# Linear attention's sums over tokens: one product of 128 rows and 130 columns against two of 64 rows and 65 columns

**Profile.** The page is one execution under the profiler, slowest core; times in us unless marked ns, Lnnn a source line. Parts: engine busy times, 40 slices in busy tenths (PEclk is TensorE's granted clock), DMA queues, the critical chain, the costliest instruction groups (busy, mean ns, idle before and its releaser), DMA issues.

```text
span 767.5 us, 15037 instructions
## 1 busy us (share of the span) xinstructions
PE 753.8 (98%) x5326; PEld 675.1 (88%) x5327; DVE 343.2 (45%) x885; ACT 316.7 (41%) x699; POOL 346.1 (45%) x288
## 2 busy tenths in 40 slices
PE   8999999999999999999999999999999999999996
PEld 7888888888888888888888888999999999999996
DVE  6788877211123444244334446773862332332231
ACT  4898889333242322322242222454324325325220
POOL 6888892354222222222233222268627627528421
PEclk9999999999999999999999999999999999999999
DMA  9788871110050000200020000450173613521111
GB/s 336 283 283 303 322 262 32 42 42 27 1 204 16 1 1 0 109 0 0 0 83 27 1 1 0 168 194 28 32 261 106 197 56 123 163 61 31 31 62 33
DMA packets 26602, 75.30 MB, mean 98 GB/s; under 512 B 3248, under 2 KB 4656, under 8 KB 26432
## 3 DMA queue, kind: packets, MB, share of 16 engines
q1 hardware_dynamic: 22864, 64.13, 23.4%
q0 software_dynamic: 3264, 10.03, 4.4%
q10 hardware_dynamic: 432, 0.59, 0.2%
HBM read 61.11 MB, written 13.63 MB: 97 GB/s over the span
## 4 chain that ended last, share of the span: by engine, by line
PE 90%; DVE 4%; ACT 4%; issue 1%; POOL 0%; POOLq 0%; ACTq 0%; DVEq 0%
PE pj L854 24%; PE nm L1066 13%; PE pj L1523 8%; PE kv L1066 6%; PE tr L1066 6%; PE kv L1567 6%; PE nm L1567 6%; PE nm L1523 5%; PE kv L351 4%; PE pj L334 4%; PE nm L414 1%; PE pj L1580 1%; ACT qfT L482 1%; PE tr L1519 1%; DVE raw L1000 1%
## 5 line engine op out<-in xcount | busy, mean ns | idle before, releaser
L1039 POOL TENSOR_TENSOR gl<-sg,gh 128x512 fp32r<-128x512 f32 (+1 forms) x80 | 94.8, 1186 | 285.3 <-ACT gh L876 285.3
L870 DVE TENSOR_TENSOR sg<-pj,sg 128x512 f32<-128x512 f32 (+1 forms) x80 | 51.0, 637 | 210.6 <-ACT sg L863 210.6
L863 ACT ACTIVATE sg<-pj 128x512 f32<-128x512 f32 (+1 forms) x80 | 44.4, 555 | 140.3 <-PE pj L854 140.2
L854 PE MATMUL pj<-xh,win_h 128*128 128x512 f32 x256 | 100.0, 391 | 0.0
L854 PE MATMUL pj<-xh,win_l 128*128 128x512 f32 x256 | 99.6, 389 | 0.0
L854 PE MATMUL pj<-xl,win_h 128*128 128x512 f32 x256 | 99.6, 389 | 0.0
L876 ACT ACTIVATE gh<-sg 128x512 fp32r<-128x512 f32 (+1 forms) x80 | 47.4, 592 | 100.0 <-PE tr L1066 61.0
L1523 PE MATMUL pj<-xTh,W 128*128 128x288 f32 x320 | 71.3, 300 | 0.2 <-DVE xTl L1782 0.2
L1000 DVE SCALAR_TENSOR_TENSOR raw<-pj,xT 128x512 f32<-128x512 f32 x96 | 62.5, 689 | 20.0 <-ACT pj L941 13.2
L1327 POOL TENSOR_TENSOR W<-wraw,W 128x1024 fp32r<-128x1024 f32 x28 | 66.3, 2397 | 8.2 <-ACT W L1323 8.2
L854 PEld LDWEIGHTS pj<-xh,win_l 128*128 128x128 f32 x256 | 48.1, 188 | 10.0
(11 more groups left out here) (309 smaller groups left out, 1792.3 us busy)
## 6 DMA issues: line engine op xcount, KB each, us to landing
wraw<-in_moe_w SPq DMA_DIRECT2D x7, 2048.0 KB, 10.6
ve<-in_v_z SPq DMA_DIRECT2D x16, 585.0 KB, 5.4
qk<-in_qk_n SPq DMA_DIRECT2D x14, 576.0 KB, 6.7
qkT<-in_qk_t SPq DMA_DIRECT2D x14, 576.0 KB, 6.3
y_rows<-ys SPq DMA_DIRECT2D x18, 256.0 KB, 2.4
stage<-in_moe_w_in SPq DMA_DIRECT2D x8, 512.0 KB, 4.9
y_early<-ys SPq DMA_DIRECT2D x16, 256.0 KB, 2.9
stage<-in_moe_w_out SPq DMA_DIRECT2D x4, 512.0 KB, 4.2
```

The source lines that it names most:

```text
L854: mm = eng.matmul(ph[f % 3][:, 0:tiles_of(n) * P], w[f // F1A][:, c, f % F1A, :], x[:, c, :], start=(c == 0 and w is win_h and x is bh), s ...
L863: eng.activation(sg[f % 2][:, at], ph[f % 3][:, at], ACT.Sigmoid, scale=1.702).then_inc(a_sg, 1)
L870: eng.tensor_tensor(sg[f % 2][:, at], ph[f % 3][:, at], sg[f % 2][:, at], ALU.mult).then_inc(v_g, 1)
L1039: eng.tensor_tensor(gl[f % 3][:, at], sg[f % 2][:, at], gh[f % 3][:, at].bitcast(F32), ALU.subtract).then_inc(g_gl, 1)
```

**Timings so far.**

- Time, median of 3 runs: 768.9 us (768.38 to 769.44)
- Span of the profiled execution: 767.5 us
- Busy, of the span: TensorE products, weight loads: 753.8 us (98%), 675.1 us (88%)
- Busy: VectorE, ScalarE, GpSimd: 343.2, 316.7, 346.1 us
- The same in 54 to 71 us, of 17: products, loads, VectorE, ScalarE, GpSimd: 16.66, 14.82, 13.67, 15.44, 14.79 us
- Granted clock of TensorE in that stretch: 1.00
- DMA in that stretch: share 0.76, 277 GB/s

**Task.**

```python
def phi(x):
    proj = np.einsum('bhsd,md->bhsm', x, omega)          # 128 features
    h = proj - np.sum(x * x, axis=-1, keepdims=True) / 2.0
    return np.exp(h - np.max(h, axis=-1, keepdims=True)) / np.sqrt(m)
q_p, k_p = phi(q_s), phi(k_s)
kv = np.einsum('bhsm,bhsd->bhmd', k_p, v)
z = np.sum(k_p, axis=2)
num = np.einsum('bhsm,bhmd->bhsd', q_p, kv)
den = np.einsum('bhsm,bhm->bhs', q_p, z)[..., None] + 1e-06
attn_out = num / den
```

**Modification.** The sums of the two heads become separate products: 64 rows, 65 columns, each head in a bank of its own (the banks `tr` and `kv`, now one tensor of two banks). The values are laid out without the zeros, half as large. The first turn of q writes `nm[0]` and the second `tr`, where the first wrote `tr` and the second `nm[0]`; their waits go with them. On VectorE the division of the first half of the outputs goes ahead of two other operations.

```diff
-    kvz = at("kvz", [P, VW], 32256)
+    kvz = at("kvz", [P, 2, HW], 32256)
-    ve = [at(f"ve{a}", [P, RJ, VW], 53760 + 4704 * a) for a in range(2)]
+    ve = [at(f"ve{a}", [P, RJ, HW], 53760 + 2368 * a) for a in range(2)]
-    qf_banks = (tr, nm[0], kv)
+    qf_banks = (nm[0], tr, kv)
 # sums
             for j in range(RJ):
-                mm = eng.matmul(kv[:, 0:VW], feat[a][:, j, :], ve[a][:, j, :],
-                                start=(j == 0), stop=(j == RJ - 1))
+                for r in range(2):
+                    rows = slice(HD * r, HD * r + HD)
+                    mm = eng.matmul(trkv[:, r, 0:HW], feat[a][rows, j, :], ve[a][rows, j, :],
+                                    start=(j == 0), stop=(j == RJ - 1))
             mm.then_inc(p_kv, 1)
 # turn_qf
             if g == 0:
-                need(eng, a_qf, 3 * i)
+                need(eng, v_nm, OG * (i - 1) + 1)
             elif g == 1:
-                need(eng, v_nm, OG * (i - 1) + 1)
-            else:
                 eng.wait_ge(a_kv, i + 1)
 # turn_x
             if g == 0:
                 eng.wait_ge(v_nm, 2 * OG * (n + 1))
-                eng.wait_ge(a_qf, 3 * unit + 1)
+                eng.wait_ge(a_qf, 3 * unit + 2)
 # output
-                                    qfT[:, j, HD * b:HD * b + HD], kvz[:, b * HW:(b + 1) * HW],
+                                    qfT[:, j, HD * b:HD * b + HD], kvz[:, b, :],
 # copy_kv
-            eng.activation(kvz[:, :], kv[:, 0:VW], ACT.Copy, scale=1.0 / FEAT).then_inc(a_kv, 1)
+            eng.activation(kvz[:, :, :], trkv[:, :, 0:HW], ACT.Copy, scale=1.0 / FEAT).then_inc(a_kv, 1)
 # front, VectorE
             shift(*x, 0)
             if w:
+                divide(*w, 0)
                 denom(*w, 1)
             less(*x, 0)
             if w:
-                divide(*w, 0)
                 invert(*w, 1)
```

More of the change, by code:

```diff
@@ L31 @@
 HW = HD + 1
-VW = 2 * HW
 O_GROUPS = [(0, 5), (5, 9)]
@@ L102, in attention @@
     stage = [at(f"stage{a}", [P, WCH], 40960 + 4096 * a) for a in range(2)]
-    ve = [at(f"ve{a}", [P, RJ, VW], 53760 + 4704 * a) for a in range(2)]
+    ve = [at(f"ve{a}", [P, RJ, HW], 53760 + 2368 * a) for a in range(2)]
     sqt = at("sqt", [P, 2 * RJ, HD], 49152)
     xs = at("xs", [P, RJ, 2, HD], 67776)
-    pj, tr, kv, nms = banks
+    pj, trkv, nms = banks
+    tr, kv = (trkv[:, r, :] for r in range(2))
     nm = [nms[:, r, :] for r in range(2)]
     last_x = (kv, tr, pj[1][:, 1, :])
-    qf_banks = (tr, nm[0], kv)
+    qf_banks = (nm[0], tr, kv)
     x_banks = (tr, nm[1], kv)
@@ L2012, in build @@
         pj = [ctx.enter_context(nc.psum_tensor(f"pj{a}", [P, 2, 512], F32)) for a in range(2)]
-        tr, kv = (ctx.enter_context(nc.psum_tensor(name, [P, 512], F32)) for name in ("tr", "kv"))
+        trkv = ctx.enter_context(nc.psum_tensor("trkv", [P, 2, 512], F32))
+        tr, kv = (trkv[:, r, :] for r in range(2))
         nms = ctx.enter_context(nc.psum_tensor("nm", [P, 2, 512], F32))
@@ L2035, in build @@
         attn = attention(nc, ctx, qk_t, qk_n, v_z, om_2, moe_w_in, moe_w_out, xT, win, wo, ident,
-                         at_attention, (pj, tr, kv, nms), dense)
+                         at_attention, (pj, trkv, nms), dense)
         experts = experts_part(nc, ctx, logits, y_rows, y_early, y_done, moe2_w1, moe2_w2, out, ident, at,
@@ L2086, in laid_out @@
     qk_t = qk.reshape(UNITS, P, PG, 2, GT, HD).transpose(0, 3, 5, 2, 4, 1)
-    v_z = np.zeros((UNITS, P, RJ, VW), np.float32)
+    v_z = np.ones((UNITS, P, RJ, HW), np.float32)
+    v_z[:, :, :, 0:HD] = units(v)
     om_2 = np.concatenate([omega.T, omega.T])
[L2089 to L2092, removed]
     return {"qk_t": qk_t.reshape(UNITS, P, T2 * P), "qk_n": qk.reshape(UNITS, P, 2 * RJ * HD),
-            "v_z": v_z.reshape(UNITS, P, RJ * VW), "om_2": om_2}
+            "v_z": v_z.reshape(UNITS, P, RJ * HW), "om_2": om_2}
 def kernel(**inputs):
```

**Forecast.** TensorE was taken to set the pace, narrowly. About 0.2 us net a unit made 3 us over 15 units; half to two thirds of it, plus 1.5 to 2 us, gave 770.6 us, range 764.5 to 773.0.

**Effect.** The edit hardly moved the run time (+0.35%).

| | before | after |
|---|---|---|
| Time, median | 769.09 us (768.38 to 769.93, 7 runs) | 771.56 us (770.87 to 772.91, 7 runs) |
| Span of the profiled execution | 767.5 us | 770.4 us |
| 54 to 71 us: products, loads, VectorE, ScalarE, GpSimd | 16.66, 14.82, 13.67, 15.44, 14.79 us | 16.52, 14.71, 13.51, 15.38, 15.23 us |
| DMA in that stretch: busy share, rate | 0.76, 277 GB/s | 0.78, 250 GB/s |

The ratio is 1.0035, with a 95% interval of 1.0025 to 1.0046: the kernel became slower, by 2.5 us.

The account below looks back on a forecast made before the run.

Parts of the forecast that it names:

- The sum behind them: Whole loop: 0.33 us later per unit, about 0.2 net, 3 us over 15 units; half to two thirds counted, plus 1.5 to 2.
- The sums don't get shorter: Sums on TensorE: loads already set the pace at 0.112 us each, so 36 passes take 1.98 us against 2.09.
- 0.051 us for each load of 64 rows: Load spacing taken from the projection's 64-row loads, applied to the sums' 36 loads: 1.98 us in all.
- The second turn waits for the copy: Turns of q in each unit: second loads near 69.72 instead of 69.27, third at 70.05, 0.33 us later.
- the net 0.2 us: Each unit: 0.33 us later, less the gain of the 64-row sums, about 0.2 us; 3 us over 15 units.
- 0.21 us of waiting for ScalarE: Next projection in one kind of unit: 0.21 us of slack, so only half to two thirds of the loss counts.
- The 64-row sums gain 0.1 to 0.15 us: Sums in each unit: 0.1 us gained from paired loads, perhaps 0.15 with the shorter last product.
- the smaller traffic of the values: Values' DMA loads, 585 KB a unit, halve; products don't wait for these queues; gives a few tenths of a microsecond.
- The divide moved forward lets the first turn start as before: VectorE in each unit: the earlier divide should let the first turn of q start as now; no loss counted.
- 15 units: Number of loop units over which about 0.2 us net each was summed to 3 us.

**Why the prediction was right, and where it was not.**

The forecast was 770.6 us and slower; measured were 771.56, against 769.09 before. The direction and the size held. The sum behind them was half of the story, and that the number came out so near is partly luck: it had a cost too small, a gain missing and nothing for the last unit.

The main cause of the outcome is a new wait for a bank, in two places. In each unit the second turn of q now waits until ScalarE has copied the sums; in the last unit the first turn waits until VectorE has divided the outputs before. The loop, from the sums of unit 1 to those of unit 15, took 108.80 us instead of 107.60, 1.2 more; the wait in the last unit cost 1.0 us, and in some executions the clock fell behind it, which cost 1.55 us more.

*The sums don't get shorter, because the weight loads set their pace.* This held. The loads of a unit's sums took 2.09 us with 18 passes of 130 columns and 2.09 us with 36 passes of 65. The prediction had 1.98 for the latter: it took 0.051 us for each load of 64 rows, but they come in pairs, one pair every 0.11 us. With 128 rows and 65 columns, twice as many, they took 4.09 us and the kernel 799.3 us. The Trainium skill, in "TensorE: Matmul & The Clock Gate", section "LDWEIGHTS (loading the stationary operand)", says the same of the load: its time goes by the columns of the weights. The traces agree, with 182 to 188 ns for a load of 64x128 and 186 to 193 ns for one of 128x128.

*The second turn waits for the copy: 0.33 us a unit, half to two thirds of the net 0.2 us on the path, 1.5 to 2 us in all.* The wait was right, its share was not. With only that wait added to the kernel before, it took 773.52 us, 4.65 more: 0.34 us a unit in the trace, so next to nothing was absorbed. The prediction wanted to use 0.21 us of waiting for ScalarE at a later projection. That wait is still there, 0.20 us, with the second turn held back: ScalarE's work there comes later by as much, and is no slack.

*The 64-row sums gain 0.1 to 0.15 us.* Inside the sums this was right: counted from their first product, the second turn starts 0.14 us sooner than in the kernel with the wait alone (2.67 against 2.81 us). A second gain was missing. From the last product of the projection to the first of the sums it was 0.20 us with sums of 128 rows and is 0.08 to 0.11 with sums of 64, as the projection has them: another 0.11 us a unit. No run isolates which property of the products does it. Together the two are 0.25 us a unit, or nearly all of the 3.6 us by which the loop lost less (1.2 us) than with the wait alone (4.8 us); little is left for the smaller traffic of the values. The two errors, a wait that costs all of its 0.34 us and a gain that is 0.25 us, nearly cancelled: with the last unit mended (its first turn behind the first dense block), the kernel took 770.18 us, 1.3 us above before, where the prediction had 1.5 to 2.

*The divide moved forward lets the first turn start as before.* True in the loop: the first turn starts 2.07 us behind the first product of the sums, and 2.23 us without that move, when the mended kernel took 770.98 us instead of 770.18. False in the last unit, for which the sum had no term at all: the prediction read the loop and took "15 units" of it. In the last step VectorE does other work first, 2.62 us of splitting the dense layer's input, and the divide isn't moved forward there. TensorE waited 1.01 us for it. With the first turn put behind the first dense product, the median fell by 1.4 us. Of that, 1.0 us is the wait (771.17 us in executions at full clock against 770.18).

*The clock wasn't in the sum at all.* After that wait, 5 of 12 executions took 1.55 us more, and in the profiled one of them the granted clock was 0.50 in the next two microseconds. With the wait filled with products, 7 of 7 executions stayed at 771.6 us or less.

**What to carry to other kernels.**

When a change lets an operation write another buffer, list who must leave that buffer, and look at this wait in the first and the last step as well as in the loop: there the other engine may be doing something else. Before halving the moving side of a product, look at how its weight loads are spaced; if they stand as close as those of a product with a few moving columns, only fewer or concurrent loads help. And in a loop where two engines are tight, cover a wait with work of the same group (one more turn before the wait), not with work whose move delays the other engine.

**What the runs showed of the hardware.**

- An idle microsecond of TensorE can cost more than itself, and not each time. With the same 1.01 us of waiting in both profiled executions, the granted clock fell to 0.50 (1.2 GHz) for the next products in one and stayed at 1.00 in the other; the five executions with the lower mean clock took 772.72 us in the median and the other seven 771.17, 1.55 us less. Why the one and not the other stays open.
- Products of float32 with weights of 128 columns came every 0.111 us a pass, whether 65 or 130 columns moved. Two 64-row products in different halves of the rows and in different banks together took the time of one, (2.09 - 0.19) / 35 = 0.054 us a pass; their loads start 0.006 us apart, and the next two follow 0.11 us behind.
- Behind a projection of 64-row products, the first product of 128-row sums started 0.20 us after the last one, in each unit, with its load at the same time as itself. The first product of 64-row sums started 0.08 to 0.11 us after it, with its load 0.11 us ahead. This is read from the traces; no run changed it alone.
- The change gives each head's sums a bank of its own, and that is what makes the turn wait, 0.34 us a unit against the 0.25 that the 64-row products give back. The Trainium skill, in "TensorEngine Tiling (Array Packing)", section "Restrictions and Gotchas", says that different row tiles can't use one bank at the same time. No run here tried it with one bank.
